# A down product that does its four high parts first and then its four low parts

### What is the reference?

```python
w = softmax(weight_gen, axis=-1)                     # 4 x 4096 x 8 heads x 7 taps
out = einsum('bshk,bskhg->bshg', w, x_unfolded)      # causal 7-tap convolution of x, 4 x 4096 x 192
x = out.reshape(16384, 192)
gate = 1 / (1 + exp(-(x @ w_gate)))                  # 192 -> 1536
val = x @ w_val                                      # 192 -> 1536
return gate * val @ w_out                            # 1536 -> 192, float32
```

### What does the change do?

In `down`, the loop over the four blocks is split in two. The first loop does the four matmuls with `h_hi`, and the second the four with `h_lo`. The wait ahead of the first loop is for `h_hi` of this unit; the wait for `h_lo` stands between the loops.

```diff
-                pe.wait_ge(h_lo_done, 2 * FC * pair + k + 1)
+                pe.wait_ge(h_hi_done, 2 * FC * pair + k + 1)
                 for b in range(TI):
                     if j == 0 and b % 2 == 0:
                         wait(pe, y_copied, 2 * (t - 1) + b // 2 + 1)
-                    cols = slice(b * P, (b + 1) * P)
-                    pe.matmul(y_ps[:, b, 0:2 * D], h_hi[k % HB][:, cols],
+                    pe.matmul(y_ps[:, b, 0:2 * D], h_hi[k % HB][:, b * P:(b + 1) * P],
                               w2_parts[:, j].rearrange("p a d -> p (a d)"),
                               start=(j == 0), stop=False, skip_group_check=True)
-                    mm = pe.matmul(y_ps[:, b, 0:D], h_lo[k % HB][:, cols], w2_parts[:, j, 0],
+                pe.wait_ge(h_lo_done, 2 * FC * pair + k + 1)
+                for b in range(TI):
+                    mm = pe.matmul(y_ps[:, b, 0:D], h_lo[k % HB][:, b * P:(b + 1) * P], w2_parts[:, j, 0],
                                    start=False, stop=(j == FC - 1), skip_group_check=True)
                     if j == FC - 1 and b == 1:
                         mm.then_inc(y_half_done, 1)
```

### What does the profiler show before the change?

How to read it: one execution, slowest core, us unless ns; L and a number is a source line. 1 busy time by engine, 2 the same in 40 slices (tenths; PEclk the granted TensorE clock), 3 DMA queues, 4 the chain that set the end, 5 groups by cost and what they waited for, 6 DMA issues and landing times.

```text
span 1379.0 us, 19765 instructions
## 1 busy us (share of the span) xinstructions
PE 1348.3 (98%) x7104; PEld 1177.8 (85%) x7104; DVE 1004.7 (73%) x1457; ACT 602.3 (44%) x982; POOL 0.7 (0%) x6
## 2 busy tenths in 40 slices
PE   3999999999999999999999999999999999999998
PEld 2888888888888888888888888888888888888887
DVE  7977767777677777767777677777777777687753
ACT  3444444344444444534445443444444445344443
POOL 0000000000000000000000000000000000000000
PEclk9999999999999999999999999999999999999999
DMA  7011002011020110102011020110201102010000
GB/s 224 3 45 44 35 9 75 11 47 40 0 75 11 47 40 15 60 11 75 11 40 35 11 75 11 47 40 0 75 11 47 40 0 75 11 66 14 12 0 23
DMA packets 16182, 52.21 MB, mean 38 GB/s; under 512 B 1840, under 2 KB 6956, under 8 KB 16168
## 3 DMA queue, kind: packets, MB, share of 16 engines
q1 hardware_dynamic: 16168, 52.02, 10.9%
HBM read 39.43 MB, written 12.58 MB: 38 GB/s over the span
## 4 chain that ended last, share of the span: by engine, by line
PE 91%; DVE 0%; ACT 0%; ACTq 0%; issue 0%
PE up_ps L617 61%; PE y_ps L629 20%; PE y_ps L632 9%; PE turn_ps L594 1%; PE turn_ps L597 0%; ACT y_parts L329 0%; ACTq L61 0%; DVE y L579 0%; DVE a_rem L443 0%
## 5 line engine op out<-in xcount | busy, mean ns | idle before, releaser
L452 DVE TENSOR_TENSOR hid<-up_ps,sig 128x512 f32<-128x512 f32 x384 | 265.6, 692 | 289.6 <-PE up_ps L617 123.1
L629 PE MATMUL y_ps<-w_parts,h_hi 128*128 128x384 f32 x1536 | 461.6, 356 | 0.0
L319 ACT CAST h_hi<-hid 128x512 fp32r<-128x512 f32 x384 | 238.5, 621 | 446.4 <-DVE hid L452 446.4
L632 PE MATMUL y_ps<-w_parts,h_lo 128*128 128x192 f32 x1536 | 385.1, 251 | 0.0
L314 ACT ACTIVATE sig<-up_ps 128x512 f32<-128x512 f32 x384 | 229.9, 599 | 273.2 <-PE up_ps L617 272.9
L456 DVE TENSOR_TENSOR h_lo<-hid,h_hi 128x512 fp32r<-128x512 f32 x384 | 264.4, 688 | 70.7 <-ACT h_hi L319 68.0
L617 PE MATMUL up_ps<-a_hi,w_hi 128*128 128x512 f32 x768 | 310.9, 405 | 3.9 <-DVE a_rem L443 3.6
L632 PEld LDWEIGHTS y_ps<-w_parts,h_lo 128*128 128x128 f32 x1536 | 292.4, 190 | 13.8
L617 PE MATMUL up_ps<-a_rem,w_hi 128*128 128x512 f32 x768 | 304.1, 396 | 0.0
L617 PE MATMUL up_ps<-a_hi,w_lo 128*128 128x512 f32 x768 | 302.7, 394 | 0.0
L617 PE MATMUL up_ps<-a_lo,w_hi 128*128 128x512 f32 x768 | 302.1, 393 | 0.0
(11 more groups left out here) (36 smaller groups left out, 347.9 us busy)
## 6 DMA issues: line engine op xcount, KB each, us to landing
x_in<-in_x_dram SPq DMA_DIRECT2D x30, 960.0 KB
out_dram<-y SPq DMA_DIRECT2D x31, 384.0 KB, 2.4
gen<-in_weight_gen_dram SPq DMA_DIRECT2D x15, 224.0 KB, 2.5
w_raw<-in_moe_w_out_dram SPq DMA_DIRECT2D x1, 1152.0 KB, 6.7
w_raw<-in_moe_w_gate_dram SPq DMA_DIRECT2D x6, 128.0 KB, 6.1
w_raw<-in_moe_w_val_dram SPq DMA_DIRECT2D x6, 128.0 KB, 6.1
x_in<-in_x_dram SPq DMA_DIRECT2D x1, 768.0 KB
x_in<-in_x_dram SPq DMA_DIRECT2D x4, 135.0 KB
```

The costliest lines, as they stand in the source:

```text
L319: act.copy(h_hi[k % HB][:], hid[k % 2][:]).then_inc(h_hi_done, 1)
L452: dve.tensor_tensor(hid[k % 2][:], val_ps(k)[:], sig[k % 2][:], ALU.mult).then_inc(hid_done, 1)
L629: pe.matmul(y_ps[:, b, 0:2 * D], h_hi[k % HB][:, cols], w2_parts[:, j].rearrange("p a d -> p (a d)"), start=(j == 0), stop=False, skip_gro ...
L632: mm = pe.matmul(y_ps[:, b, 0:D], h_lo[k % HB][:, cols], w2_parts[:, j, 0], start=False, stop=(j == FC - 1), skip_group_check=True)
```

### How fast was the old version?

| what | value |
|---|---|
| median of 3 runs | 1382.22 us (1380.74 to 1382.52) |
| the profiled execution, its time | 1380.86 us |
| the profiled execution, its span | 1379.0 us |
| TensorE matmul busy | 1348.3 us, 98% |
| TensorE weight load busy | 1177.8 us, 85% |
| VectorE busy | 1004.7 us, 73% |
| ScalarE busy | 602.3 us, 44% |
| granted TensorE clock | 1.0 |

### What was predicted before the run?

TensorE's dense matmuls were taken to bound the kernel. Grouping, 1.12 us against 1.13 for a down product, would save 0.01 us x 384 units, 4 us at most; half was taken, giving 1380 us, range 1357 to 1402.

### Did it help?

The edit hardly moved the run time (+0.41%).

The kernel after takes 1387.12 us, the median of six runs (1386.25 to 1389.45); the kernel before took 1382.17 us beside it (1380.74 to 1383.65). The measured ratio, which is not taken as the quotient of these medians, is 1.0041, with a 95% interval of 1.003 to 1.0052: slower by about 5 us, where 1380 us was predicted.

The account below looks back on a forecast made before the run.

Parts of the forecast that it names:

- effects of up to 29 us either way: Down product, three slots of each of 384 units: 0.025 us more gives 1411 us; the mirror image saves as much, 1353 us.
- The argument that TensorE never waits for the low part: High loads' 14.4 us of idle time: h_lo ended only 0.2 us, so waiting for it later releases nothing.
- The second wait was free: Between high and low matmuls: the wait for h_lo, long satisfied, should hide behind a running matmul.
- the sum 4 x 0.17 + 4 x 0.11 = 1.12 us: Grouped down product: four high matmuls at 0.17 us and four low slots at 0.11, against 1.13 us in the old order.
- 0.03 us: Later high matmuls of the old down product: time above the first one's 0.17 us, put down to the low matmul ahead.
- a load not yet paid for: Behind a low matmul: a load occupies the loader 0.11 us, more than the matmul's 0.09; whatever comes next pays the rest.
- the forecast gain of 10 ns in a unit: Down product: grouping saves 0.01 us in each of 384 units, 4 us at most, of which half was taken.
- The strongest way to a slower kernel: Four low parts in a row pile up 0.025 us in three slots of each unit, 29 us; slower in all: 0.29.
- some 0.02 us for the last low matmul's load: Up product behind the old down product: pays about 0.02 us, raising the old 1.11 us to 1.13.

### Why was the prediction wrong?

The forecast was 1380 us and no clear change; the kernel took 1387.12 us where the kernel before took 1382.17, a ratio of 1.0041 with an interval clear of 1. That lies inside the forecast range of 1357 to 1402 us, but the range was that wide for effects of up to 29 us either way that did not come, so it bears out nothing of the mechanism.

**What the change cost.** The main cause is the order of the eight matmuls, and not the second wait. The new order with a single wait ahead of it kept the loss: 1387.45 us, and 84.32 us for a pair of tiles as with two waits. The old order, high and low in turns, took 1381.68 us with the second wait added, and 83.97 us for a pair as before. The time that a matmul takes of TensorE, its slot, is read here from the starts of the weight loads. By these the new, grouped down product is 1149.1 ns long in place of 1132.5, the up product behind it 2310.9 in place of 2314.2: 13.3 ns more in a plain unit, 14.7 in the mean of all, 5.65 us over 384 units.

**Right: there was no wait to save.** The argument that TensorE never waits for the low part was borne out: only 0.2 us of idle time had been put down to it, of the 14.4 us ahead of all 1536 high loads (and not of the first ones alone, as the prediction has it). The second wait was free, as forecast.

**Wrong: the sum 4 x 0.17 + 4 x 0.11 = 1.12 us.** The prediction took the 0.17 us of the first high matmul for all four, and put what the later ones took above it (0.03 us) down to the low matmuls ahead of them, as a load not yet paid for. The 0.11 us for a low slot was right: 108 to 112 ns. Most of the 0.03 us was indeed such a load: with the low slot at 108 ns in place of 0.09 us, the later high slots in turns are 176 ns. But 5 to 6 ns of each were not, and the 0.17 did not hold for all four. Four high matmuls in a row took 170.8, 174.2, 177.4 and 185.0 ns, 707 in place of 680, with no low matmul among them. When the low matmuls were widened to 384 columns, so that every matmul was longer than a load, the first four slots were the same 171 to 185 ns in turns and grouped. So the higher slots were no debt of the low matmuls that grouping could clear, and the sum came to 1.149 us, where the old order took 1.1325: the forecast gain of 10 ns in a unit was a loss of 17 in the down product.

**Half right: the way to be slower.** The strongest way to a slower kernel was said to be that four low parts pile up what a long matmul pays off, 29 us in all. Low matmuls in a row do take more, 441.8 ns for four in place of 433.3, but that is 8.4 ns in a unit, 3.2 us. It is also not what decides: with the order high, high, four lows, high, high, the four lows took 443 ns and the kernel 1374.06 us, the fastest of all.

**Left out: the up product.** The prediction let it pay some 0.02 us for the last low matmul's load and otherwise counted no change in it. It does change, though its ten matmuls were the same in every run: 2314 ns behind high and low in turns, 2311 grouped, 2305 with two high and two low in turns, 2296 with four highs between pairs of lows, 2278 with four lows between pairs of highs. These differences are as large as those in the down product, and the ranking of the orders comes from the two together.

**What is shown of the cause, and what is open.** The low slots are not set by their columns: narrowed from 192 to 128 columns, the four took 441.7 ns still. With the low matmuls at 384 columns both orders had the same 90.56 us for a pair, so the order matters with low matmuls of 192 columns and not with 384; no width between was run. The Trainium skill, in "TensorE: Matmul & The Clock Gate", section "LDWEIGHTS (loading the stationary operand)", gives the time of a load as its columns divided by 1.2 in ns, 106.7 for 128 columns; the trace agrees, with 108.2 ns as the smallest mean slot of a low matmul in any order. No run changed the time of a load itself, so that loads set these slots is argued from this and not shown by an experiment.

Long slots start uneven and settle: 173.3 ns at 384 columns, 226.7 at 512. An estimate from these and 108.3 ns for a low slot gives 4 x 173.3 + 4 x 108.3 + 10 x 226.7 = 3393 ns for a unit that is settled throughout. The old order lies 53 ns above that, the grouped one 67, and four lows between pairs of highs 27. Why a run of equal matmuls starts with uneven slots (171 to 185 ns for the same instruction) and why the up product settles faster behind some orders than behind others stays open.

### What carries over to other kernels?

When TensorE has no idle time left, regrouping its matmuls moves the time only through their spacing, and that is read from the distances between the starts of successive weight loads over many units, not from one unit's rows at 10 ns. Short matmuls whose slot no longer follows their columns (here 108 ns at 192 and at 128 columns alike) are where order mattered. Try several orders: a satisfied wait cost nothing here, and the orders of the same eight matmuls lay between 1374.06 and 1387.45 us. Count the untouched matmuls behind the change as well: here they gave back between 3 and 37 ns of each unit without transposes.

### What did the runs show of the hardware that was not expected?

An up matmul of 512 columns had slots of 225 to 236 ns in one and the same unit, in a pattern that repeated in each unit. Where the up product had settled (with four lows between pairs of highs, or with low matmuls of 128 columns) it ran its last slots at 226.7 ns each; eight matmuls of 384 columns in a row ended at 173.3. The steady unit was always a whole multiple of 6.67 ns: 3420, 3433.3, 3440, 3446.7, 3460 and 3720 ns, the same to 1 ns in each of twelve pairs of tiles. The Trainium skill, in "TensorE: Matmul & The Clock Gate", section "Back-to-back issue gap", gives about 131 ns for a matmul of 512 columns in a stream of loads and matmuls and 216 ns for one by itself; no slot of such a matmul between 300 and 1300 us was below 224 ns here, and the measurement decides.

In the profiled run of the kernel after, the granted clock fell for a short stretch. Busy time by windows (window, its us, busy us of PE, PEld, DVE, ACT, POOL with their instructions, then the granted clock, the DMA share and GB/s):

```profile
105.00:112.00 7.00, 5.47 (x33) 4.75 (x31) 4.01 (x7) 2.96 (x6) 0.00 (x0) 1.00 0.00 0
112.50:115.80 3.30, 3.30 (x9) 2.53 (x9) 0.00 (x0) 0.60 (x1) 0.00 (x0) 0.50 0.00 0
```

TensorE was busy 5.47 of 7.00 us ahead of it, with a wait of 1.78 us for VectorE, and then ran at 0.50, the lower of its two levels (1.2 GHz). Between the down products on either side of it the kernel went from 0.87 us ahead of the kernel before to 0.73 us behind, and 1.59 us of that lie in the ten up matmuls of the stretch (3.99 us in place of 2.40). The order is not what the clock fell for: the kernel before (first row) had the same wait, 1.79 us, and stayed at 1.0 behind it, and the old order with the second wait added (second row) had such a stretch at 0.50:

```profile
113.20:116.50 3.30, 3.30 (x17) 2.88 (x18) 0.73 (x2) 0.61 (x2) 0.00 (x0) 1.00 0.00 0
...
70.10:73.40 3.30, 3.30 (x11) 2.82 (x10) 0.69 (x1) 2.76 (x4) 0.00 (x0) 0.50 0.50 198
```

So the two spans (1379.0 and 1385.2 us) differ by more than the steady stretch explains. A start of the down products that was 1.1 us earlier, in the prologue, makes up for most of it.
